# Block 1's input brought back to token order: 32x32 blocks on VectorE and transfers between partitions in place of products with the identity

## The diff under test

The three turns of a unit are now made per group of 128 features (k) instead of per chunk. VectorE transposes each 32x32 block of `x_t[:, k, :]` into a buffer `blocks`, and 16 transfers a unit (one for each pair of partition groups of 32) carry the blocks to the partitions of their tokens in `x`. The turn stands right after the same group's `act`. The columns of `x` are then in another order than before, so the columns of `w_ch2` and the rows of the second block's first weight are permuted outside the kernel, and the last residual sum writes `o_sb` in the order of the reference with three operations a tile instead of one. The nine products of a unit, their PSUM bank uses and ScalarE's six copies are gone. A path that runs only for extreme gates is adapted too.

```diff
-TURN_AT = [(2, 4, 6), (1, 1, 3)] + [(0, 1, 2)] * (NU - 3) + [(-4, -3, -2)]
+TURN_FIRST_AT = (1, 2, 3)
...
+    for k, s in enumerate(TURN_FIRST_AT):
+        then.setdefault(s, []).append(("turn", k))
     for u in range(NU):
-        for j, f in enumerate(TURN_AT[u]):
-            at = then.setdefault(u * NF + f, [])
-            at.insert(0 if u * NF >= GROUPS_AT[LATE - PAIRS] else len(at), ("turn", u * HC + j))
-        then.setdefault(u * NF + max(TURN_AT[u][-1] + 2, -1), []).append(("stats", u))
+        then.setdefault(u * NF + (2 if u else 8), []).append(("stats", u))
...
-            then[made[u * PAIRS + k + 1]].append(("act", u * KD + k))
+            then[made[u * PAIRS + k + 1]] += [("act", u * KD + k), ("turn", u * KD + k)]
...
             def fill_gaps(u):
...
-                    sy.wait_ge(s_turn, HC * u)
+                    sy.wait_ge(s_turn, KD * u)
...
+            def turn_rows(u):
+                b, c, chunks = UNITS[u]
+                sy.wait_ge(s_turn, KD * (u + 1))
+                for i in range(BLOCKS):
+                    for j in range(BLOCKS):
+                        src = blocks[i * SQ:(i + 1) * SQ, j, :, :, :].rearrange("p c k r -> p c (k r)")
+                        dst = x[j * SQ:(j + 1) * SQ, b, c:c + chunks, i * LINE:(i + 1) * LINE]
+                        engine.dma_start(dst, src).then_inc(s_x, 16)
...
                 if m % PAIRS == 1:
                     fill_gaps(m // PAIRS - 1)
+                if m % PAIRS == 0 and m >= 2 * PAIRS:
+                    turn_rows(m // PAIRS - 2)
+            turn_rows(NU - 2)
             fill_gaps(NU - 1)
...
-                    if what == "turn":
-                        b, c0, _ = UNITS[m // HC]
-                        c, src = c0 + m % HC, hid_banks[BANK_AT[0][what, m]][:, 0:DIM].rearrange("p (k s r) -> p k s r", k=KD, s=2)
-                        ac.wait_ge(s_turn, m + 1)
-                        dst = x[:, b, c, PW:DIM].rearrange("p (k s r) -> p k s r", k=KD, s=2)
-                        engine.activation(dst, src[:, :, :, 0:D], ACT.Copy).then_inc(s_x)
-                        dst = x[:, b, c, 0:PW].rearrange("p (s k r) -> p k s r", k=KD, s=2)
-                        engine.activation(dst, src[:, :, :, D:ROW_B], ACT.Copy).then_inc(s_x)
...
+            def turn(m):
+                u, k = divmod(m, KD)
+                ve.wait_ge(s_y_t, 2 * (u * PAIRS + k + 2))
+                ve.wait_ge(s_gap, 96 * (u + 1))
+                if u:
+                    ve.wait_ge(s_x, TURNED * u)
+                src = x_t[:, k, :].rearrange("p (c j t) -> p c j t", c=HC, t=SQ)
+                dst = blocks[:, :, :, k, :].rearrange("p j c r -> p c j r")
+                engine.transpose(dst, src).then_inc(s_turn)
...
-                        engine.tensor_tensor(dst, acc[j][:, 0:DIM], x[:, b, c, :], ALU.add).then_inc(s_res)
+                        for to, at, src in zip(in_pairs(dst), in_pairs(acc[j][:, 0:DIM]), in_lines(x[:, b, c, :])):
+                            last = engine.tensor_tensor(to, at, src, ALU.add)
+                        last.then_inc(s_res)
...
-                    if what == "turn":
-                        te.wait_ge(s_const, 64)
-                        te.wait_ge(s_y_t, 2 * PAIRS * (m // HC + 1))
-                        te.wait_ge(s_gap, 96 * (m // HC + 1))
-                        bank_free(0, (what, m))
-                        cols = slice(m % HC * CH, (m % HC + 1) * CH)
-                        for k in range(KD):
-                            t = engine.transpose(hid_banks[BANK_AT[0][what, m]][:, k * P:(k + 1) * P], x_t[:, k, cols],
-                                                 ident[:, :])
-                        t.then_inc(s_turn)
```

More of the change, by code:

```diff
@@ L44 @@
 WC, GAP = FF // KD, ROW_B - D
+SQ = 32
+BLOCKS = P // SQ
+LINE = KD * SQ
+TURNED = 16 * BLOCKS * BLOCKS
 class Once:
@@ L212, in bank_uses @@
             for what in () if r else PLAN.get(n * NF + f, ()):
-                if what[0] == "turn":
-                    use(what, two())
                 if what[0] == "sums" and what[1] + 1 < LATE or what[0] == "product" and what[1] + 2 >= LATE:
@@ L268, in build_program @@
         x_t = sb("x_t", [P, KD, HT])
+        blocks = sb("blocks", [P, BLOCKS, HC, KD, SQ])
         bn = sb("bn", [P, 2, 6])
@@ L433, in load_weight @@
                     if r:
-                        sy.wait_ge(s_gx, 2 * B * PAIRS)
+                        sy.wait_ge(s_gx, 4 * B * PAIRS)
                     else:
@@ L476, in load_recurrent @@
                     if q:
-                        sy.wait_ge(s_gx, 2 * q)
+                        sy.wait_ge(s_gx, 4 * q)
                     engine.dma_start(g_f[:, :], f_t[b, p, :, :]).then_inc(s_gin, 16)
@@ L497, in rest @@
                 for g in range(2 * KD, PIECES):
+                    if g == 2 * KD + 2 and r == 0:
+                        turn_rows(NU - 1)
                     load_weight(r, g)
@@ L658, in stages @@
                         if p and u:
-                            ac.wait_ge(s_turn, HC * u)
+                            ac.wait_ge(s_turn, KD * (u - 1) + p)
                             ac.wait_ge(s_act, n_in(0, u - 1, p - 1))
@@ L701, in after_recurrence @@
                 if r:
-                    ac.wait_ge(s_gx, 2 * B * PAIRS)
+                    ac.wait_ge(s_gx, 4 * B * PAIRS)
                 else:
@@ L837, in stages @@
                         engine.tensor_tensor(lo, x_t[:, k, :], hi.bitcast(F32), ALU.subtract).then_inc(s_act)
+                    if what == "turn":
+                        turn(m)
                     if what == "decay":
@@ L860, in statistics @@
                 if r == 0:
-                    ve.wait_ge(s_x, 2 * HC * (n + 1))
+                    ve.wait_ge(s_x, TURNED * (n + 1))
                 else:
-                    ve.wait_ge(s_gx, 2 * PAIRS * (b + 1))
+                    ve.wait_ge(s_gx, 4 * PAIRS * (b + 1))
                 for j in range(chunks):
@@ L877, in arrange @@
                 b, c0, chunks = UNITS[n]
-                ve.wait_ge(s_gx, 2 * PAIRS * (b + 1))
-                ve.wait_ge(s_turn, TILES)
+                ve.wait_ge(s_gx, 4 * PAIRS * (b + 1))
+                ve.wait_ge(s_turn, KD * NU)
                 if n:
@@ L882, in arrange @@
                 for j in range(chunks):
[L883 to L886, removed]
+                    dst = x_t[:, j, :].rearrange("p (k i r) -> p i k r", k=KD, i=BLOCKS)
+                    src = x[:, b, c0 + j, :].rearrange("p (i k r) -> p i k r", i=BLOCKS, k=KD)
+                    engine.tensor_copy(dst, src).then_inc(s_norm)
             def bank_of(first):
@@ L903, in up, with in_pairs, in_lines @@
                                             ALU.max, ALU.subtract).then_inc(s_hid)
+            def in_pairs(t):
+                rest = t[:, PW:DIM].rearrange("p (k s d) -> p k s d", k=KD, s=2)
+                return rest[:, :, :, 0:SQ], rest[:, :, :, SQ:D], t[:, 0:PW].rearrange("p (s k d) -> p s k d", s=2, k=KD)
+            def in_lines(t):
+                lines = t.rearrange("p (s h k r) -> p k s h r", s=2, h=2, k=KD)
+                first = t.rearrange("p (s h k r) -> p s k h r", s=2, h=2, k=KD)
+                return lines[:, :, :, 0, :], lines[:, :, :, 1, 0:D - SQ], first[:, :, :, 1, D - SQ:SQ]
             def residual(r, n):
@@ L1012, in recurrent, with pair_parts, pair_lines @@
                     ve.wait_ge(s_gpe, (q + 1) * (D // EB))
[L1013 to L1016, removed]
+                    for i in range(2):
+                        src = ring[i][:, 0:HC * PW].rearrange("p (c e h) -> p c h e", c=HC, h=2)
+                        for at, to in zip(pair_parts(src, p), pair_lines(b, i * HC, p)):
+                            engine.tensor_copy(to, at).then_inc(s_gx)
+            def pair_parts(src, p):
+                if p:
+                    return src[:, :, :, 0:SQ], src[:, :, :, SQ:D]
+                return [src[:, :, h, :].rearrange("p c (k e) -> p c k e", k=KD) for h in range(2)]
+            def pair_lines(b, c, p):
+                dst = x[:, b, c:c + HC, :].rearrange("p c (s h k r) -> p c s h k r", s=2, h=2, k=KD)
+                if p:
+                    return dst[:, :, :, 0, p - 1, :], dst[:, :, :, 1, p - 1, 0:D - SQ]
+                return [dst[:, :, s, 1, :, D - SQ:SQ] for s in range(2)]
             stages(opening_stages())
@@ L1147, in bank_free @@
                     te.wait_ge(s_act, n_in(r, before[1], before[2]))
-                if before[0] == "turn":
-                    te.wait_ge(s_x, 2 * (before[1] + 1))
                 if before[0] == "product":
@@ L1169, in block_input @@
                     if n < NU:
-                        te.wait_ge(s_norm, 2 * (n * HC + j + 1))
+                        te.wait_ge(s_norm, n * HC + j + 1)
                         src = x_t[:, j, k * P:(k + 1) * P]
@@ L1294, in recurrent @@
                         if q:
-                            te.wait_ge(s_gx, 2 * q)
+                            te.wait_ge(s_gx, 4 * q)
```

(5 more changed lines are left out.)

## What the kernel has to compute

```python
f = 1.0 / (1.0 + np.exp(-f_logit))
for t in range(S):
    state = f[:, :, t, :, None] * state + np.einsum('bhd,bhe->bhde', k[:, :, t], v[:, :, t])
    y[:, :, t] = np.einsum('bhd,bhde->bhe', q[:, :, t], state)
x = y.transpose(0, 2, 1, 3).reshape(B, S, H * D)
# block 1
xn = (x - mean(x)) / sqrt(var(x) + 1e-06) * g_ln
x = x + relu(xn @ w_ch1) @ w_ch2
# block 2
xt = x.transpose(0, 2, 1)
u = x + (relu(xt @ w_tok1) @ w_tok2).transpose(0, 2, 1)
out = u + relu(u @ m_ch1) @ m_ch2
```

## The kernel as it stood

| what | value |
|---|---|
| median time of 3 runs (lowest to highest) | 822.23 us (821.65 to 823.22) |
| profiled execution, its time / its span | 822.82 / 821.0 us |
| TensorE busy (L1188 to L1190 and L1203 to L1205: 3456 products of 384 columns) | 783.8 us, 95% |
| TensorE's share of the chain that ended last | 85% |
| VectorE / ScalarE / GpSimd busy | 419.9 (51%) / 227.8 (28%) / 51.7 (6%) us |
| turns on TensorE, L1058 | 72 products, 270 ns median each, first at 61.0 us, last at 411.6 us |
| gap transfers, L470 | 48, issue 589 ns median, 1.9 us from issue to landing |
| mean busy share of the DMA engines | 16.1% |

### One profiled run, no edit

The page is one execution under the profiler, slowest core; times in us unless marked ns, Lnnn a source line. Parts: engine busy times, 40 slices in busy tenths (PEclk is TensorE's granted clock), DMA queues, the critical chain, the costliest instruction groups (busy, mean ns, idle before and its releaser), DMA issues.

```text
span 821.0 us, 12996 instructions
## 1 busy us (share of the span) xinstructions
PE 783.8 (95%) x5394; PEld 748.0 (91%) x5394; DVE 419.9 (51%) x816; ACT 227.8 (28%) x475; POOL 51.7 (6%) x58
## 2 busy tenths in 40 slices
PE   3879999999999999999999999999999999999995
PEld 2568888899989999899999999999999999999995
DVE  7679688867677676774354365422222222222311
ACT  2634423232332323322332142312121212121210
POOL 1241001001010010100000000000000000000000
PEclk9989999999999999999999999999999999999999
DMA  8741212221221212200201220000000000000000
GB/s 238 202 96 34 78 30 73 65 74 34 66 61 46 73 34 66 63 11 9 78 13 65 77 77 1 1 30 1 30 0 30 1 30 1 30 1 30 20 11 32
DMA packets 37330, 39.19 MB, mean 48 GB/s; under 512 B 16016, under 2 KB 34704, under 8 KB 37264
## 3 DMA queue, kind: packets, MB, share of 16 engines
q1 hardware_dynamic: 37264, 38.29, 16.1%
HBM read 32.38 MB, written 4.72 MB: 45 GB/s over the span
## 4 chain that ended last, share of the span: by engine, by line
PE 85%; DVE 7%; issue 3%; ACT 2%; DMA 1%; SPq 1%; POOL 0%; DVEq 0%; ACTq 0%; POOLq 0%
PE bank L1203 12%; PE bank L1204 12%; PE bank L1205 12%; PE bank L1190 11%; PE bank L1188 11%; PE bank L1189 11%; PE bank L1133 2%; PE bank L1104 2%; PE bank L1095 2%; PE bank L1119 1%; DVE scores L853 1%; PE bank L1259 1%; PE bank L1257 1%; PE bank L1258 1%; DMA w_raw<-in_w_ch 1%
## 5 line engine op out<-in xcount | busy, mean ns | idle before, releaser
L902 DVE SCALAR_TENSOR_TENSOR hid_lo<-bank,hid_hi 128x384 fp32r<-128x384 f32 x192 | 106.5, 555 | 282.7 <-ACT hid_hi L682 282.0
L682 ACT ACTIVATE hid_hi<-bank 128x384 fp32r<-128x384 f32 x192 | 94.4, 492 | 444.5 <-PE bank L1190 444.5
L1203 PE MATMUL bank<-w_hi,hid_hi 128*128 128x384 f32 x576 | 197.7, 343 | 0.9 <-DVE hid_lo L902 0.9
L1188 PE MATMUL bank<-act_hi,w_hi 128*128 128x384 f32 x576 | 195.2, 339 | 1.2 <-DVE hid_lo L902 0.7
L1205 PE MATMUL bank<-w_hi,hid_lo 128*128 128x384 f32 x576 | 193.5, 336 | 0.0
L1204 PE MATMUL bank<-w_lo,hid_hi 128*128 128x384 f32 x576 | 193.4, 336 | 0.0
L1190 PE MATMUL bank<-act_hi,w_lo 128*128 128x384 f32 x576 | 192.9, 335 | 0.0
L1189 PE MATMUL bank<-act_lo,w_hi 128*128 128x384 f32 x576 | 192.4, 334 | 0.0
L1203 PEld LDWEIGHTS bank<-w_hi,hid_hi 128*128 128x128 f32 x576 | 108.6, 189 | 2.0 <-DVE hid_lo L902 1.3
L1188 PEld LDWEIGHTS bank<-act_hi,w_hi 128*128 128x128 f32 x576 | 108.3, 188 | 2.1 <-DVE hid_lo L902 1.1
L1204 PEld LDWEIGHTS bank<-w_lo,hid_hi 128*128 128x128 f32 x576 | 108.7, 189 | 0.0
(11 more groups left out here) (71 smaller groups left out, 673.6 us busy)
## 6 DMA issues: line engine op xcount, KB each, us to landing
fs<-in_f_t SPq DMA_DIRECT2D x32, 168.0 KB, 2.5
ks<-in_k_t SPq DMA_DIRECT2D x32, 168.0 KB, 2.6
qs<-in_q_t SPq DMA_DIRECT2D x32, 168.0 KB, 2.9
vs<-in_v_n SPq DMA_DIRECT2D x32, 144.0 KB, 3.2
w_raw<-in_w_ch SPq DMA_DIRECT2D x6, 768.0 KB, 8.8
w_raw<-in_m_ch SPq DMA_DIRECT2D x6, 768.0 KB, 4.5
out<-o_sb SPq DMA_DIRECT2D x24, 192.0 KB, 1.9
t_raw<-in_w_tok SPq DMA_DIRECT2D x2, 768.0 KB, 5.4
```

The source lines that it names most:

```text
L682: engine.activation(hid_hi[:, t % HID, 0:w], src, ACT.Relu).then_inc(s_hid_hi)
L902: engine.scalar_tensor_tensor(hid_lo[:, t % HID, 0:w], src, 0.0, hid_hi[:, t % HID, 0:w].bitcast(F32), ALU.max, ALU.subtract).then_inc(s_hid)
L1188: engine.matmul(pb, w1_hi[:, k, cols], hi, start=k == 0, stop=False)
L1203: engine.matmul(dst, hid_hi[:, i, cols], w2_hi[:, f, :], start=f == 0, stop=False)
```

## On the chip

About level: a run takes 0.46% less time than it did.

The changed kernel takes 818.33 us (median of 7 runs, 816.64 to 819.5) against 821.65 us (820.76 to 823.27) of the kernel before in the same runs. The ratio is 0.9954, with a 95% interval of 0.994 to 0.9969: about 3.8 us faster by the ratio, between 2.5 and 4.9 us (the two medians are 3.3 us apart). In a second set of runs the ratio was 0.995 (0.9932 to 0.9968).

A forecast was written before the change was run, and what follows sets the result against it. The prediction took TensorE to bound the kernel where the change acts. From 822.2 us it took 7 us for the turns and added 1 us early on VectorE and 0.3 us for the last sum: about 816.5 us, range 812 to 821.

The forecast's parts named there:

- TensorE bounds, and a turn costs 0.33 us of it, 8 us in all, 7 us counted: On TensorE, busy 49.98 of 50 us late: removing 24 turns saves 8 us, counted as 7 with half for two early units.
- The early loss on VectorE: about 1 us: In the early stretch, 60 to 110 us: added transposes, under 2.4 us a unit against 9 us idle, lose about 1 us.
- Statistics are planned five stages later, so I see no new wait.: Behind a unit's transfers: the statistics come five stages later, so no new wait was expected and no time was added.
- The queue: the 16 transfers are done before the gap transfers are due.: In the transfer queue: 16 transfers at 0.61 us hold it 10 us, issued some 10 us before the gap transfers are due.
- The last sum, three operations instead of one: likely 0.3 us.: At the kernel's end: only the last tile's residual sum is on the path, adding less than 1.1 us, likely 0.3 us.
- What the prediction feared most, 1 us a transfer and late gaps: Transfers over 1 us each delay gaps and act 3 us in six units: +18, 833 us; slower by over 0.2%: chance 0.13.

## Review

### Why the prediction was right, and where two of its terms were not

The main cause of the 3.8 us is that TensorE, which bounds the kernel, no longer makes 24 turns. Doubling their products in the kernel before added 7.3 us. A good half of that, some 4 us, is lost again: in unit 0 behind two transposes on VectorE, and in units 2 to 5 behind the statistics that now come earlier. The later place of unit 7's statistics gives 1.5 us back. The sum from the measured parts: -7.5 (turns, by the trace with the products doubled: 0.64 us in unit 0, 1.03 us in unit 1, 5.84 us behind it) + 2.4 (unit 0) + 1.7 (statistics) - 1.5 (unit 7) + 0.3 (last sum) = -4.6 us, against -3.8 us timed (-2.5 to -4.9) and -5.7 us in the one profiled pair. ScalarE's copies of the turns are gone too, and need no term: with the statistics out of the way units 2 to 5 gained 0.91 to 1.01 us each, and doubling the products alone had added 0.95 to 0.98 us to each.

- **TensorE bounds, and a turn costs 0.33 us of it, 8 us in all, 7 us counted.** Right. The 7 us had only half of the first two units' turns; the trace has 1.7 of their 2 us. The price was read from the distances between starts (0.24 us to the next product, 0.09 us more on the one behind), not from the 270 ns of each product's duration, which would have given 72 x 0.27 = 19 us. Doubling the products gave 0.30 us a turn by the time, 0.32 us by the trace.
- **The early loss on VectorE: about 1 us.** Too small. It was guessed from VectorE's little idle time between 60 and 110 us, not from who waits behind the transposes, and that it agrees with the order's part below is luck. The first two of unit 0's transposes, 0.57 us each, stand ahead of the keys that TensorE waits for, and delay them by 0.93 us. Behind the idle time, 3.15 us instead of 0.98 us, the granted clock fell to 0.50 from 70 to 72 us, which cost 1.4 us more. With the three transposes moved behind the keys, unit 0 took 60.69 us instead of 63.06 us. The prediction had no term for the clock. All three traces with the early transposes show its fall there, and none of the three traces of the kernel before and its variants does. With the transposes moved one of two does, behind 1.79 us of idle time. So the 0.93 us are shown to come from the order; that the clock's 1.4 us come from it is not shown, since TensorE also reaches this wait earlier without its turns, and waits longer for that alone (2.28 us with the order repaired, 0.98 us before).
- **"Statistics are planned five stages later, so I see no new wait."** This step failed. It asked only whether the transfers had landed, which they had. It did not ask what stands behind the statistics: at stage 2 their 2.2 us on VectorE come just ahead of a recurrence item, the item's sums come later, and TensorE waits 0.73 us for them instead of 0.24 us in units 3 and 5, and 0.33 us instead of nothing in units 2 and 4. With the statistics two stages later, the units from 2 to 6 took 248.47 us instead of 250.20 us, so 1.7 us was lost there.
- **The queue: the 16 transfers are done before the gap transfers are due.** Right. They took 10.98 us, 0.69 us each instead of the assumed 0.61 us, and the gap transfers started 4.3 us earlier than before (272.31 against 276.58 us). What the prediction feared most, 1 us a transfer and late gaps, did not come about.
- **The last sum, three operations instead of one: likely 0.3 us.** Right. From the last product's start to the end of the last sum it was 0.93 us before (811.87 to 812.80 us) and 1.21 us after (806.91 to 808.12 us).
- **Not foreseen: 1.5 us at unit 7.** Before, GpSimd's power at 421.48 us stood right ahead of its reduction over partitions, which started only at 428.47 us with 5.90 us of idle time for which nothing was waited. VectorE waited 6.46 us for the result, and TensorE 1.5 us for the tiles that VectorE had not split. The change moved the last statistics, VectorE's part of 2.1 us and GpSimd's power, behind the reduction. Doing only that in the kernel before made it 1.6 us faster (0.5 to 2.9 us). How much of it VectorE's part and how much GpSimd's gap is worth was not told apart. The Trainium skill's page "GPSIMD Engine Reference" (section "Instruction dispatch") says that the first call of a freshly loaded kernel of this engine pays about 6 us that no instruction in the profile shows. The 5.90 us are of that size, and the other trace with this order has 5.79 us. But the profile shows no DMA traffic in the gap, and in six traces the reduction is the first to come after 27 to 36 us of idle time and starts at once. No run here shows that code was loaded, and the cause of the gap stays open.

The predicted 816.5 us is 1.8 us below the measured median. That it came so near is in part luck: the losses were 4.4 us where the prediction had 1.3 us, and the 1.5 us at unit 7, which it did not foresee, made up half of the difference. Without them the kernel would have come out near 820 us, some 2 us faster than before instead of the forecast 5.7 us.

With both repairs made in the changed kernel (unit 0's three transposes behind the keys, the statistics of units 1 to 6 two stages later) the ratio is 0.9907 (0.9888 to 0.9926), against 0.995 (0.9932 to 0.9968) of the changed kernel in the same runs. That is 7.6 us below the kernel before, 1.5 us of it from unit 7's statistics, with the same transposes and transfers.

### What to carry to other kernels

What work costs a pipelined engine is read from the distances between the starts around it, here 0.33 us for three products that each show 0.27 us. When work moves to an engine with idle time, look in its fixed order at which instruction stands behind the new one, and who waits for that one. Two transposes of 0.57 us cost 0.93 us in one place here, with a fall of the clock of 1.4 us behind the wait, and those of units 2 to 5 cost nothing. Check each block of work that moves along, here the statistics, in the same way: whether its inputs are there is only half of the question.

### What the runs showed of the hardware

- VectorE transposes 128x384 fp32 elements in 32x32 blocks in 571 ns, about as long as a sum of two operands of that size (549 ns), though the result goes out in strides. The Trainium skill's page "VectorE: DVE Perf Modes" (section "The three transpose paths") says that this operation turns 32x32 blocks only and not a whole 128x128 tile; the 16 transfers a unit are the price of that here, 0.69 us each in the queue.
- The granted clock of TensorE fell to 0.50 behind 3.15 us of idle time in three of three traces, behind 1.79 us in one execution, and not behind 2.28 us in another. Earlier, behind 5.02 to 5.06 us of idle time that ended between 53.9 and 56.7 us, it was 0.50 in all eight traces, with and without the change. The length of one idle time does not decide it alone. What else does stays open.
- The changed kernel's executions with a mean granted clock of 0.989 took 816.64 and 817.05 us, those with 0.986 to 0.987 took 818.11 to 819.5 us. A difference of 1 to 2 us between two executions of this kernel is of that size. The places of a gain were therefore read from distances between starts within one trace.
- GpSimd's reduction over partitions took 0.38 us and started at once after 27 to 36 us of idle time in six traces, but 5.90 and 5.79 us late right behind another operation in two.
